# Masked attention ahead of two feed-forward layers: key bits from full rows, masks compared out of PSUM, reciprocals moved as transposes

### What does this kernel compute?

```python
def _attn_ref(q, k, v, proj):              # q, k, v: (2, 8, 768, 64); proj: (64, 6)
    q_bits = (np.einsum('bhsd,dk->bhsk', q, proj) > 0).astype(np.int64)
    k_bits = (np.einsum('bhsd,dk->bhsk', k, proj) > 0).astype(np.int64)
    powers = 2 ** np.arange(6)
    mask = np.sum(q_bits * powers, -1)[:, :, :, None] == np.sum(k_bits * powers, -1)[:, :, None, :]
    scores = np.where(mask, scale * np.matmul(q, k.transpose(0, 1, 3, 2)), -1000000000.0)
    attn = np.exp(scores - np.max(scores, axis=-1, keepdims=True))
    attn = attn / (np.sum(attn, axis=-1, keepdims=True) + 1e-09)
    return np.matmul(attn, v)

x = attention output as (1536, 512)
x = _moe_ref(x, w_in, w_out)               # 512 -> 2048 -> 512, h * tanh(softplus(h))
out = _moe2_ref(x, w_gate, w1, w2)         # 8 experts 512 -> 1024 -> 512, balanced routing
```

### What was edited?

The key-bit products of the low part used 64 rows (`pk_st[0:D]` against `k_mask[0:D]`); they now use 128 rows with a new weight tile `pk_top` whose lower half is zero, and `k_mask` is cleared once at the start so that its lower half is a number from the first. The key masks were a compare into `k_bits` and two multiplications on DVE from SBUF to SBUF; they are now two compares straight from PSUM into `k_mask`, each without the factor, and the factor of both sides goes into the query mask on ACT. The PSUM buffer of the key bits is released by the second compare. The products with the identity that turned the reciprocals are now transposes. Adding epsilon and spreading the reciprocals go from DVE to ACT, and the inversion on DVE stands one step earlier.

```diff
@@ -83,16 +83,17 @@
     shared.prob_at = nc.sbuf_base
     prob = sb("prob", [P, 4, S])
     q_bits = sb("q_bits", [P, S], BF16)
-    k_bits = sb("k_bits", [P, S], BF16)
     p_raw = sb("p_raw", [P, 2, P])
-    assert nc.sbuf_base - shared.prob_at == 32 * NC
+    pq_hi = sb("pq_hi", [P, 2, P], F32R)
+    pk_st = sb("pk_st", [P, 2, P], F32R)
+    assert nc.sbuf_base - shared.prob_at >= 32 * NC
 
     shared.turned_at = nc.sbuf_base
     p_turned = sb("p_turned", [P, 2, 2, QT, HS])
     v_sb = sb("v_sb", [P, 4, QT, D])
-    pq_hi = sb("pq_hi", [P, 2, P], F32R)
     pq_lo = sb("pq_lo", [P, 2, P], F32R)
-    pk_st = sb("pk_st", [P, 2, P], F32R)
+    pk_top = sb("pk_top", [P, 2, P], F32R)
+    eps_col = sb("eps_col", [P, 1])
     consts = sb("mask_rows", [P, 6])
     one = sb("one", [P, 1])
     neg_max = sb("neg_max", [P, 4])
@@ -108,6 +109,8 @@
     consts_loaded = sem("consts_loaded")
     first_loaded = [sem(f"first_loaded{i}") for i in range(4)]
     proj_ready = sem("proj_ready")
+    cleared = sem("cleared")
+    eps_set = sem("eps_set")
     head_parts = sem("head_parts")
     q_copied = [sem(f"q_copied{i}") for i in range(4)]
     first_highs = sem("first_highs")
@@ -208,6 +211,7 @@
         pool.wait_ge(proj_ready, 6)
         pool.tensor_tensor(pk_st[D:P, :, :], p_raw[D:P, :, :], as_f32(pk_st[D:P, :, :]), ALU.subtract)\
             .then_inc(proj_ready, 1)
+        round_high(pool, pk_top[0:D, :, :], p_raw[0:D, :, :], one[0:D, :]).then_inc(proj_ready, 1)
 
         def split(h):
             slot, raw = h % 4, h % 2
@@ -231,7 +235,7 @@
             pool.tensor_tensor(x_slice(x_lo, pair), o_norm[:, :], as_f32(x_slice(x_hi, pair)),
                                ALU.subtract).then_inc(x_lo_ready, 1)
 
-        pool.wait_ge(proj_ready, 7)
+        pool.wait_ge(proj_ready, 8)
         for pair in range(1, PAIRS):
             if pair >= 3:
                 x_low(pair - 3)
@@ -257,7 +261,8 @@
                 if h >= 2:
                     pe.wait_ge(q_copied[h % 4], 16 * ((h - 2) // 4 + 1))
                 pe.wait_ge(q_masked, h + 1)
-                pe.wait_ge(k_masked, h + 1)
+                pe.wait_ge(k_masked, pair + 1)
+                pe.wait_ge(items_used, bits_item(pair, 1) + 1)
             pe.wait_ge(items_used, item - 1)
             q_cols = slice(t * P, (t + 1) * P)
             for c in range(2):
@@ -284,7 +289,7 @@
                     if side == 0:
                         parts += [(pq_hi[:, j, :], q_st[:, slot, cols]), (pq_lo[:, j, :], q_st[:, slot, cols])]
                     else:
-                        parts += [(pk_st[:, j, :], k_hi[:, slot, cols]), (pk_st[0:D, j, :], k_mask[0:D, slot, cols])]
+                        parts += [(pk_st[:, j, :], k_hi[:, slot, cols]), (pk_top[:, j, :], k_mask[:, slot, cols])]
                 for i, (w, x) in enumerate(parts):
                     last = pe.matmul(score_ps[item % 2][:, c, 0:HS], w, x, start=(i == 0), stop=(i == 3))
             last.then_inc(items_ready, 1)
@@ -324,8 +329,7 @@
                 pe.wait_ge(normed, c)
             for t in range(3):
                 rows = inv_wide[:, t, :, :].rearrange("p j d -> p (j d)")
-                last = pe.matmul(out_ps[(c + 1) % 2][:, t * P:(t + 1) * P], rows, ident[:, :],
-                                 start=True, stop=True)
+                last = pe.transpose(out_ps[(c + 1) % 2][:, t * P:(t + 1) * P], rows, ident[:, :])
             last.then_inc(recips_ready, 1)
 
         def step(n):
@@ -348,6 +352,8 @@
             pe.transpose(turn_ps[0][:, 0:P], ident[:, :], ident[:, :])
         pe.wait_ge(proj_ready, 7)
         bits(0, 0)
+        pe.wait_ge(proj_ready, 8)
+        pe.wait_ge(cleared, 2)
         bits(0, 1)
         scores(0)
         scores(1)
@@ -381,25 +387,23 @@
                               score_ps[item % 2][:, :, 0:HS], -SCALE, -MASKED, ALU.mult, ALU.min,
                               accum_out=neg_max[:, slot:slot + 1]).then_inc(items_used, 1)
 
-        def compare(bits, item, offset):
+        def compare(rows, item, op, offset):
 
             dve.wait_ge(items_ready, item + 1)
-            dve.tensor_scalar(bits[D:P, :].rearrange("p (c k) -> p c k", c=2),
-                              score_ps[item % 2][D:P, :, 0:HS], 0.0, consts[D:P, offset:offset + 1],
-                              ALU.is_gt, ALU.subtract).then_inc(items_used, 1)
+            return dve.tensor_scalar(rows.rearrange("p (c k) -> p c k", c=2), score_ps[item % 2][D:P, :, 0:HS],
+                                     0.0, consts[D:P, offset:offset + 1], ALU.is_gt, op)
 
         def query_bits(pair):
+
             if pair >= 1:
                 dve.wait_ge(q_masked, 2 * pair)
-            compare(q_bits, bits_item(pair, 0), 0)
+            compare(q_bits[D:P, :], bits_item(pair, 0), ALU.not_equal, 0).then_inc(items_used, 1)
 
         def key_bits(pair):
+
             item = bits_item(pair, 1)
-            compare(k_bits, item, 1)
-            dve.wait_ge(items_used, item + 1)
-            for j in range(2):
-                dve.tensor_scalar(k_mask[D:P, (2 * pair + j) % 4, :], k_bits[D:P, :], consts[D:P, 4 + j:5 + j],
-                                  None, ALU.mult).then_inc(k_masked, 1)
+            compare(k_mask[D:P, 2 * pair % 4, :], item, ALU.subtract, 1).then_inc(k_masked, 1)
+            compare(k_mask[D:P, 2 * pair % 4 + 1, :], item, ALU.subtract, 1).then_inc(items_used, 1)
 
         def move_right(n):
             c, t, side = n // CS, (n % CS) // 2, n % 2
@@ -410,16 +414,10 @@
                             turn_ps[1][:, 0:HS].rearrange("p (t q) -> p t q", t=3)).then_inc(right_moved, 1)
 
         def invert(c):
-            dve.wait_ge(exps_ready, CS * (c + 1))
-            dve.tensor_scalar(sum_eps[:, :], row_sum[:, c % 2, :, :].rearrange("p t j -> p (t j)"), EPS, None,
-                              ALU.add).then_inc(eps_added, 1)
             dve.wait_ge(eps_added, c + 1)
+            if c >= 1:
+                dve.wait_ge(inv_spread, c)
             dve.reciprocal(inv_sum[:, :], sum_eps[:, :]).then_inc(inv_ready, 1)
-            dve.wait_ge(inv_ready, c + 1)
-            if c >= 1:
-                dve.wait_ge(recips_ready, c)
-            dve.tensor_copy(inv_wide[:, :, :, :].rearrange("p t j d -> p (t j) d"),
-                            inv_sum[:, :].unsqueeze(2).to_broadcast([P, 6, D])).then_inc(inv_spread, 1)
 
         def normalise(c):
             cols = slice((c % 2) * HS, (c % 2 + 1) * HS)
@@ -441,13 +439,17 @@
             if w >= 2 and i == 0:
                 normalise(w - 2)
             move_right(n)
-            if w >= 1 and i == 1:
+            if w >= 1 and i == 0:
                 invert(w - 1)
             if s == 6 and pair + 1 < PAIRS:
                 query_bits(pair + 1)
             if s == 7 and pair + 1 < PAIRS:
                 key_bits(pair + 1)
 
+        dve.memset(eps_col[:, :], EPS).then_inc(eps_set, 1)
+
+        dve.memset(as_f32(k_mask[D:P, :, :]), 0.0).then_inc(cleared, 1)
+        dve.memset(as_f32(pk_top[D:P, :, :]), 0.0).then_inc(cleared, 1)
         dve.memset(shared.ones[:, :], 1.0).then_inc(shared.ones_ready, 1)
         for h in range(2):
             dve.wait_ge(first_highs, h + 1)
@@ -498,8 +500,22 @@
 
             act.wait_ge(items_used, bits_item(pair, 0) + 1)
             for j in range(2):
-                act.mul(q_mask[D:P, (2 * pair + j) % 4, :], q_bits[D:P, :], consts[D:P, 2 + j:3 + j])\
+                act.mul(q_mask[D:P, (2 * pair + j) % 4, :], q_bits[D:P, :], consts[D:P, 4 + j:5 + j])\
                    .then_inc(q_masked, 1)
+
+        def add_eps(c):
+            if c >= 1:
+                act.wait_ge(inv_ready, c)
+            act.wait_ge(exps_ready, CS * (c + 1))
+            act.activation(sum_eps[:, :], row_sum[:, c % 2, :, :].rearrange("p t j -> p (t j)"), ACT.Identity,
+                           bias=eps_col[:, 0:1]).then_inc(eps_added, 1)
+
+        def spread(c):
+            act.wait_ge(inv_ready, c + 1)
+            if c >= 1:
+                act.wait_ge(recips_ready, c)
+            act.activation(inv_wide[:, :, :, :].rearrange("p t j d -> p (t j) d"),
+                           inv_sum[:, :].unsqueeze(2).to_broadcast([P, 6, D]), ACT.Copy).then_inc(inv_spread, 1)
 
         def move_recips(c):
             act.wait_ge(recips_ready, c + 1)
@@ -514,7 +530,11 @@
         def step(n):
             pair, s = divmod(n, PS)
             w, i = divmod(n, CS)
+            if w >= 1 and i == 0:
+                add_eps(w - 1)
             move_left(n)
+            if w >= 1 and i == 1:
+                spread(w - 1)
             if n + 2 < STEPS:
                 exponentials(n + 2)
             if n + 3 == STEPS:
@@ -536,10 +556,13 @@
             act.activation(q_mask[0:D, h, :], q_raw[0:D, h, :], ACT.Copy).then_inc(head_parts, 4)
         act.wait_ge(consts_loaded, 32)
         query_mask(0)
+        act.wait_ge(eps_set, 1)
         for m in range(2):
             exponentials(m)
         for n in range(STEPS):
```

(2 more changed lines are left out.)

### What did one profiled run look like?

One profiled execution on the slowest core, in us unless ns is written; L12 is line 12 of the kernel. 1 busy time (PEld: TensorE's weight loads), 2 busy tenths in 40 slices (PEclk: granted clock), 3 DMA queues, 4 the chain that ended last, 5 costly groups with the idle time before them and its releaser, 6 DMA issues.

```text
span 1597.1 us, 17867 instructions
## 1 busy us (share of the span) xinstructions
PE 1579.0 (99%) x7409; PEld 1277.6 (80%) x7409; DVE 461.5 (29%) x813; ACT 459.4 (29%) x750; POOL 386.6 (24%) x192
## 2 busy tenths in 40 slices
PE   8999999999999999999999999999999999999999
PEld 6676666888888878888888888888888888888887
DVE  6777775112111233112112112111111121121121
ACT  5666656434444310211121121130121122112110
POOL 4454353444444300310220130040021012004000
PEclk8999999999999999999999999999999999999999
DMA  4222221322322200210120020020011012001000
GB/s 152 65 85 81 69 73 53 125 93 93 105 93 94 91 0 1 66 40 0 40 67 0 14 93 0 1 79 27 0 64 42 0 38 68 0 13 41 27 27 27
DMA packets 26400, 81.89 MB, mean 51 GB/s; under 512 B 3152, under 2 KB 5328, under 8 KB 26320
## 3 DMA queue, kind: packets, MB, share of 16 engines
q1 hardware_dynamic: 26320, 80.76, 15.4%
HBM read 74.85 MB, written 3.15 MB: 49 GB/s over the span
## 4 chain that ended last, share of the span: by engine, by line
PE 96%; DVE 2%; issue 1%; ACT 0%; DMA 0%; POOL 0%; SPq 0%; DVEq 0%
PE wide_ps L564 14%; PE wide_ps L565 14%; PE wide_ps L566 14%; PE ps L785 11%; PE ps L787 11%; PE ps L786 11%; PE ps L299 4%; PE ps L314 4%; PE ps L716 3%; PE ps L717 3%; PE ps L718 3%; PE wide_ps L289 2%; PE wide_ps L266 2%; PE wide_ps L267 2%; PE ps L327 1%
## 5 line engine op out<-in xcount | busy, mean ns | idle before, releaser
L864 ACT ACTIVATE g_hi<-wide_ps 128x512 fp32r<-128x512 f32 x192 | 114.8, 598 | 870.7 <-PE wide_ps L566 870.7
L963 DVE SCALAR_TENSOR_TENSOR g_lo<-wide_ps,g_hi 128x512 fp32r<-128x512 f32 x192 | 132.7, 691 | 778.9 <-ACT g_hi L864 778.9
L677 POOL TENSOR_TENSOR w_lo_early<-staged,w_hi_early 128x1024 fp32r<-128x1024 f32 x52 | 124.4, 2392 | 772.0 <-ACT w_hi_early L833 772.0
L564 PE MATMUL wide_ps<-x_hi,w_hi_early 128*128 128x512 f32 x480 | 187.1, 390 | 0.0
L564 PE MATMUL wide_ps<-x_hi,w_hi_late 128*128 128x512 f32 x480 | 186.8, 389 | 0.0
L566 PE MATMUL wide_ps<-x_hi,w_lo_early 128*128 128x512 f32 x480 | 186.8, 389 | 0.0
L565 PE MATMUL wide_ps<-x_lo,w_hi_early 128*128 128x512 f32 x480 | 186.8, 389 | 0.0
L566 PE MATMUL wide_ps<-x_hi,w_lo_late 128*128 128x512 f32 x480 | 186.8, 389 | 0.0
L565 PE MATMUL wide_ps<-x_lo,w_hi_late 128*128 128x512 f32 x480 | 186.7, 389 | 0.0
L677 POOL TENSOR_TENSOR w_lo_late<-staged,w_hi_late 128x1024 fp32r<-128x1024 f32 x56 | 133.8, 2394 | 172.6 <-ACT w_hi_late L833 172.6
L785 PE MATMUL ps<-w_hi_late,g_hi 128*128 128x512 f32 x384 | 149.9, 390 | 0.0
(11 more groups left out here) (122 smaller groups left out, 2204.5 us busy)
## 6 DMA issues: line engine op xcount, KB each, us to landing
staged<-slices SPq DMA_DIRECT2D x108, 512.0 KB, 3.5
q_raw<-q_t SPq DMA_DIRECT2D x16, 384.0 KB, 3.0
k_raw<-k_t SPq DMA_DIRECT2D x16, 384.0 KB, 4.2
v_sb<-v_p SPq DMA_DIRECT2D x16, 192.0 KB, 2.5
out<-out_sb SPq DMA_DIRECT2D x12, 256.0 KB, 2.0
q_mask<-q_st SPq DMA_DIRECT2D x14, 192.0 KB, 3.1
w_raw<-slices SPq DMA_DIRECT2D x4, 512.0 KB, 7.6
gate_raw<-w_gate SPq DMA_DIRECT2D x1, 256.0 KB, 3.1
```

Of the source, the lines that this page charges most:

```text
L564: pe.matmul(dst, w_hi[:, cols], shared.x_hi[:, c, xs], start=(c == 0), stop=False)
L677: pool.tensor_tensor(w_lo[u % 8], staged[:, u % 4, :], as_f32(w_hi[u % 8]), ALU.subtract)\
L864: act.activation(g_hi[:, j % 4, :], hid[j % 2][:, :], ACT.Relu).then_inc(expert_hi, 1)
L963: dve.scalar_tensor_tensor(out=g_lo[:, j % 4, :], in0=hid[j % 2][:, :], scalar=0.0, in1=as_f32(g_hi[:, j % 4, :]), op0=ALU.max, op1=ALU.su ...
```

### How fast was the old version?

| | |
|---|---|
| time, median of 3 runs | 1600.83 us (1600.69 to 1601.49) |
| the profiled execution: its own time, its span | 1598.84 us, 1597.1 us |
| busy share of the span | PE 99%, PEld 80%, DVE 29%, ACT 29%, POOL 24% |
| chain that ended last, by engine | PE 96%, DVE 2%, issue 1% |
| PE busy from 20 to 250 us (230 us) | 223.9 us; 46.25 us of it in the 50 us from 200 to 250 |
| granted clock, 20 to 40 / 40 to 200 / 200 to 250 / 250 to 500 us | 0.94 / 1.00 / 0.97 / 1.00 |
| first pair: the last key-bit product starts, the compare ends, two key masks written | 14.49 us, 15.99 us, 16.03 to 19.34 us |
| first pair: first scores of head 0 and of head 1 start | 17.53 us, 19.59 us |

### Did it help?

Faster: a run takes 1.3% less time than it did.

The changed kernel takes 1579.42 us (median of 4 runs, 1578.74 to 1579.73) against 1600.76 us before (1600.22 to 1601.49): a ratio of 0.9866, 95% interval 0.9849 to 0.9883, which is 21.3 us less. The profiled execution has a span of 1576.9 us, 20.2 us less than before.

What follows compares the result with a forecast made beforehand. TensorE (PE) was taken to bound attention, so what attention loses the end loses too: 10.2 + 5.3 + 6.5 + 2 - 5.4 = 18.6 us less, giving 1582 us, with 8 chances in 10 for 1575 to 1590 us.

Steps and rivals of the forecast that it cites:

- Key bits over full rows: Key-bit products in attention: full rows make them as short as the query bits, 1.45 us in each of 7 pairs, 10.2 us less.
- Transposes for the reciprocals: Turning the reciprocals on TensorE: 48 of the 96 matmul records go, at 0.11 us spacing, 5.3 us less.
- Waits and lower clock: TensorE in attention, 20 to 250 us: 5 of 6 us idle time and 1.5 us of lower clock go, 6.5 us less.
- The start: Start of the kernel: the masks end about 2 us earlier, counted as 2 us less.
- The hold of the PSUM buffer of the key bits: After the key bits: two compares hold the buffer 2.15 us, TensorE wants it after 1.38 us; 5.4 us more over 7 pairs.
- epsilon and spread on ScalarE: Adding epsilon and spreading the reciprocals on ScalarE: falls into idle time and costs nothing.
- freed VectorE time gives nothing by itself: VectorE (DVE) in attention: the time freed there was counted as no gain by itself.
- The way to be slower: Attention: compare waits lower the clock, some 2 us in 7 pairs; ScalarE work delays exponentials; about 1622 us; slower: 0.04.

### Why was the prediction right, and where its reasons were not?

The forecast was 1582 us, within 1575 to 1590 us; measured were 1579.42 us against 1600.76 us. The main cause: TensorE is busy 99% of the time and sets the end, and the change takes time out of its path. In each of seven pairs of heads the key bits are shorter by the 1.56 us that TensorE spent on changing between weights of 64 and of 128 rows (the height of the weights); each of 16 turns of reciprocals is 0.34 us shorter, because a product with the identity runs as two matmuls and a transpose as one; and the waits for VectorE operations that GpSimd blocked are gone. A pair of heads went from 32.21 to 30.26 us, and one stall of 3.29 us with a stretch at 1.2 GHz behind it, together 5.1 us, went too. The mechanism was forecast. The terms, measured by the distance between starts:

- **Key bits over full rows, 10.2 us forecast: right, a little small.** The eight products went from 2.95 to 1.49 us and the product behind them came 0.10 us sooner, 7 times 1.56 us, 10.9 us. With the 64-row products put back into the changed kernel a pair took 1.35 us more, the wait for the PSUM buffer being shorter there, and the whole 1591.97 us, 12.5 us more. That the price is in the change of height, 0.19 us each, and not in the short product, shows in the kernel before with only the order of the products changed: with half as many changes the eight products took 2.16 us.
- **Transposes for the reciprocals, 5.3 us forecast: right.** A turn went from 0.59 to 0.25 us, 5.4 us in 16; with the products put back the changed kernel took 1584.74 us, 5.3 us more.
- **Waits and lower clock, 6.5 us forecast: too small by 2.7 us.** It was added up from idle time. The six waits show 0.46 us each and cost 0.68 us, and the stall with its lower clock cost 5.1 us, together 9.2 us. GpSimd was the cause of the stall: with one wait added that kept it idle during the last masks, these took 1.16 instead of 4.84 us, 5.09 us were gained there, and the kernel took 1597.49 us, 3.1 us less.
- **The start, 2 us forecast: not settled.** The first turn of probabilities came 2.14 us earlier in the two profiles (20.15 instead of 22.29 us), but the clock alone moves the start by more: two kernels that begin alike had their first scores at 17.53 and 20.78 us.
- **The hold of the PSUM buffer of the key bits, which two compares now read one after the other, 5.4 us against: too small by 1.3 us.** The mechanism was right, the place too. The forecast was 0.77 us a pair; the seven waits show 0.70 us and cost 0.95 us each, 6.7 us. With the key bits one step later the waits vanished and the kernel took 1572.64 us, 6.8 us less than the changed one.

The sum is 10.9 + 5.4 + 9.2 + 2.1 - 6.7 = 20.9 us; 0.4 us go again between the first turn and the second pair's key bits, where TensorE now waits for a split of GpSimd. The spans differ by 20.2 us. The forecast was 18.6 us: two terms were too small on opposite sides and partly cancelled, which is luck.

Two things in the reasoning don't hold beyond the sum.

First, it priced the parts one by one, and the prices hold only together. Alone on the kernel before, full rows gave 5.5 us, transposes 2.6 us, epsilon and spread on ScalarE 7.3 us, and the masks from PSUM cost 6.5 us, together 8.9 us less; undone singly from the changed kernel they are worth 12.5, 5.3, 1.5 and 7.8 us, together 27.1 us. Between the two lies the whole, 21.3 us. The reason is GpSimd's train of splits, which runs at its own pace in each pair: as long as VectorE has a copy or a `tensor_scalar` from SBUF there, whatever moves attention by a microsecond also moves those operations against GpSimd's, and they take from 0.36 up to 2.37 us (spread) or from 1.16 up to 4.84 us (two masks). Of the three operations of an inversion (adding epsilon, the reciprocal, spreading), what goes beyond some 1.8 us is a loss of TensorE, one for one. The forecast held because the whole change takes out both kinds at once, so that the freed TensorE time meets nothing but the hold of the PSUM buffer.

Second, it said that freed VectorE time gives nothing by itself, and that epsilon and spread on ScalarE cost nothing. No cost showed, but as the only part this one gave the most, 7.3 us: not by VectorE's load, but because nothing of the inversion could be blocked any more (0.69 us a pair) and the last masks met GpSimd at a better moment (2.95 instead of 4.84 us, the stall 1.40 instead of 3.29 us). In the changed kernel it gives 1.5 us only, little beyond the spread of the runs, since the addition happens to come 0.12 us before a split. It is an insurance against an alignment more than a gain.

The way to be slower that was named (each wait for the compares bringing the lower clock) did not come: after idle stretches of 0.70 us the granted clock stayed at 1.00, after the one of 3.29 us it was 0.59.

### What carries over to other kernels?

Where GpSimd works in long instructions, look in the trace for VectorE operations of one shape with several durations. Any other edit can change which of the durations they get, so take them out together and judge the parts only then, by undoing one at a time. Don't take a time that meets its forecast for a proof: with the products reordered the kernel gained 5.4 us where 5.2 us were expected, but only some 2 us of it in the pairs of heads, where they were expected. Price a wait by the distance between starts with and without it, since 0.70 us of idle time cost 0.95 us here. Products of different weight height should stand in groups or be padded to one height, since a zero-padded product cost 0.18 us and each change of height 0.19 us. When a PSUM buffer is read twice, fill and read it where other work lies between it and the next use of the buffer: one step later was worth 6.8 us, a third of the whole change.

### What did the runs show of the hardware?

A change of weight height is dearer at the lower clock. In the start of the changed kernel with 64-row products, which ran at 1.2 GHz in this execution (granted clock 0.50 from 12 to 16 us; timeline, TensorE):

```profile
12.81 0.52 PE L294 MATMUL wide_ps<-q_st,pq_hi 128*128 128x384 f32 x1
13.13 0.52 PE L294 MATMUL wide_ps<-q_st,pq_lo 128*128 128x384 f32 x1
...
14.52 0.69 PE L294 MATMUL wide_ps<-k_hi,pk_st 128*128 128x384 f32 x1
15.14 0.69 PE L294 MATMUL wide_ps<-k_mask,pk_top 64*128 64x384 f32 x1
```

Products of one height are 0.32 us apart, alternating ones 0.62 us, so that a change costs 0.30 us instead of 0.19 us; by this spacing the first pair's key bits take about 4.6 us and would take 8 x 0.32 = 2.6 us with full rows. These 2.0 us and the 9.5 us of the seven other pairs make 11.5 of the 12.5 us that putting the 64-row products back cost. The 2.0 us were read in this one profile and not tried by themselves, and where the last 1.0 us goes is open.

The reciprocal on VectorE, 128x6 from SBUF, never took more than 0.20 us even when it was issued under a GpSimd instruction, while an addition of the same 128x6 took up to 1.71 us (in the kernel with full rows alone, at 246.95 us). Compares that read PSUM took 0.98 to 1.02 us under GpSimd's work and without it.

The idle time that a trace shows for a short wait of TensorE is less than what the wait costs, because the records' ends are modelled: 0.46 us shown cost 0.68 us, and 0.70 us cost 0.95 us.
